# Reordering the start of the first feed-forward block: weight splits, Fourier tiles and block sums

## The diff under test

Three chunks of the first weight are summed and split ahead of the first transposes (`W1_CHUNK` gives the pairs of the others, with none in pair 3), behind the combination z22 and not before z21. The small spreading of the maxima over the partitions is earlier for the first weight. Tile 2 is combined in pair 0, tile 3 in pair 1 through `late_features`, and the batch-1 middle row comes in pair 1. The statistics, transposes and splits of stage 1's input come one pair later than in other stages (`late`). The four block sums of stage 0's input are on VectorE. The last two residual additions of a stage come at the end of pair 0 of the next, not at the start of pair 1.

```diff
-LATE = {2: 4, 3: 5}
+LATE = {1: 3, 2: 4, 3: 5}
+X_FIRST = {5: (1,), 6: (3,), 7: (5,)}, {6: (1,), 7: (4,)}
+X_SECOND = {4: (0,), 5: (2,), 6: (4,), 7: (6,)}, {5: (0,), 6: (2, 3), 7: (5, 6)}
+W1_CHUNK = {1: 3, 2: 4, 4: 5, 5: 6, 6: 7}
@@ TensorE, pair(n)
-                if n == 0:
-                    features(3)
...
-                if n == 0:
-                    pe.wait_ge(fix_done, 1)
-                    middle_row(1)
...
+                if n == 1:
+                    pe.wait_ge(de_done, HALF + 1)
+                    middle_row(1)
@@ TensorE, ahead of the pairs
-            sequence(range(4))
+            sequence(range(2))
             pe.wait_ge(id_in, 16)
             pe.wait_ge(ones_done, 1)
             spread_rows(0, 1)
-            sequence(range(4, 6))
+            sequence(range(2, 4))
             spread_back(0, 1)
-            sequence(range(6, F1_FIRST))
+            sequence(range(4, F1_FIRST))
             pe.wait_ge(wall_done, 1)
-            spread_rows(1, 2)
...
             features(0)
-            spread_back(1, 2)
             middle_row(0)
             features(1)
-            sequence(range(F1_FIRST, 14))
+            sequence(range(F1_FIRST, F1_FIRST + 1))
             pe.wait_ge(fix_done, 1)
+            spread_rows(1, 2)
+            sequence(range(F1_FIRST + 1, F1_FIRST + 3))
+            spread_back(1, 2)
+            sequence(range(F1_FIRST + 3, 14))
@@ ScalarE, pair(n)
-                if n == 0:
-                    q_rows(3)
...
-                if s == 0 and i < SLOTS - 2:
-                    up_hi(0, i + 2)
+                if n in W1_CHUNK:
+                    up_hi(0, W1_CHUNK[n])
@@ ScalarE, ahead of the pairs
-            for f in range(8):
+            for f in range(5):
                 y_columns(f)
...
             up_hi(0, 0)
+            y_columns(5)
+            y_columns(6)
+            up_hi(0, 1)
+            y_columns(7)
             y_columns(8)
             q_rows(0)
+            up_hi(0, 2)
             q_rows(1)
             for f in range(9, 12):
                 y_columns(f)
             deviation(0)
-            up_hi(0, 1)
@@ VectorE, new: x_sum(s, n), the same operations as on GpSimd
+                if n == 0:
+                    dve.wait_ge(ev_done, NT * s + 2)
+                    nc.vector.tensor_tensor(t1, b12, b11, ALU.subtract).then_inc(tt_done, 1)
...
@@ VectorE, pair(n)
-                if s > 0 and i == 1:
-                    add_residual(s - 1, 2)
-                    add_residual(s - 1, 3)
...
-                if n == 0:
-                    combine(3)
                 if n in LATE:
                     combine(LATE[n])
...
-                if s == 0 and 1 <= i < SLOTS - 1:
-                    up_lo(0, i + 1)
                 dve.wait_ge(p4_done, n + 1)
...
+                if n == 0:
+                    combine(2)
+                if n == 1:
+                    fix_row(1)
                 hidden_lo(n, 1)
...
+                if n in W1_CHUNK:
+                    up_lo(0, W1_CHUNK[n])
...
                 hidden_lo(n, 0)
+                if s > 0 and i == 0:
+                    add_residual(s - 1, 2)
+                    add_residual(s - 1, 3)
@@ VectorE, ahead of the pairs
+            up_lo(0, 0)
             largest(1, 5)
+            up_lo(0, 1)
             largest(1, 6)
             largest(1, 7)
             largest_of_all(1)
-            up_lo(0, 0)
+            combine(0)
+            fix_row(0)
+            combine(1)
             tops(1, 2)
-            combine(0)
-            combine(1)
             statistics(0, range(NT))
             walls(1, 2)
             row_scale(0)
             normalise(0, range(NT))
+            up_lo(0, 2)
+            x_sum(0, 0)
+            x_sum(0, 1)
+            x_lo(0, 0)
+            x_lo(0, 1)
+            x_sum(0, 2)
             power_of_two(1)
+            x_lo(0, 2)
+            x_sum(0, 3)
+            for k in range(3, 7):
+                x_lo(0, k)
             out_scale(0)
-            up_lo(0, 1)
-            for k in range(6):
-                x_lo(0, k)
-            down_lo(0, 0)
-            x_lo(0, 6)
-            combine(2)
@@ GpSimd
             up_sums(0, 0)
+            up_sums(0, 1)
...
+            up_sums(0, 2)
             add_rows(0)
             add_rows(1)
-            up_sums(0, 1)
-            for k in range(4):
-                x_sum(0, k)
-            up_sums(0, 2)
+            up_sums(0, 3)
             add_rows(2)
             add_rows(3)
-            up_sums(0, 3)
+            up_sums(0, 4)
             add_rows(4)
-            up_sums(0, 4)
+            up_sums(0, 5)
             add_rows(5)
-            up_sums(0, 5)
             up_sums(0, 6)
```

More of the change, by code:

```diff
@@ L498, in late_features @@
                 if sin == 1:
-                    pe.wait_ge(fix_done, B)
+                    pe.wait_ge(fix_done, B - (j == HALF))
                     pe.wait_ge(de_done, j)
@@ L566, in down @@
                     if s == 0:
-                        pe.wait_ge(de_done, HALF + 1)
+                        pe.wait_ge(de_done, HALF)
                     else:
@@ L585, in pair @@
                 before = n > 0
-                turning = s + 1 if s + 1 < STAGES and i in (3, 4) else None
-                at = 2 * (i - 3)
+                late = 1 if s == 0 else 0
+                turning = s + 1 if s + 1 < STAGES and i in (late + 3, late + 4) else None
+                at = 2 * (i - late - 3)
                 if n == 0:
                     pe.wait_ge(y_done, 16)
-                if n == 2 * PAIR:
-                    pe.wait_ge(ev_done, GROUPS * NT)
-                    spread_rows(2, 5)
                 product(n, a, A11, B11, False, p1_done)
@@ L599, in pair @@
                 product(n, chain[1 - n % 2], A12, B21, False, p2_done)
-                if n == 0:
-                    features(3)
                 pe.wait_ge(z21_out, n)
                 product(n, seventh[:, 0:HT], S3, T3, False, p7_done)
-                if n == 0:
-                    pe.wait_ge(fix_done, 1)
-                    middle_row(1)
                 if n in LATE:
                     late_features(LATE[n], 0)
+                if n == 2 * PAIR:
+                    pe.wait_ge(ev_done, GROUPS * NT)
+                    spread_rows(2, 5)
                 if before:
@@ L618, in pair @@
                 product(n, seventh[:, 0:HT], A22, T4, True, p4_done)
-                if n == 2 * PAIR:
-                    spread_back(2, 5)
                 if before:
@@ L624, in pair @@
                 product(n, a, S1, T1, True, p5_done)
+                if n == 2 * PAIR:
+                    spread_back(2, 5)
+                if n == 1:
+                    pe.wait_ge(de_done, HALF + 1)
+                    middle_row(1)
                 if turning is not None:
@@ L756, in q_rows @@
             def q_rows(j):
-                act.wait_ge(f2_done, (1, 2, 3, 4, 5, 7)[j])
+                act.wait_ge(f2_done, (1, 2, 3, 4, 6, 8)[j])
                 if j >= 2:
                     act.wait_ge(de_done, j - 1)
-                frm = bank[5 + 2 * (j % 2)] if j <= HALF else spare
+                frm = bank[5 + 2 * (j % 2)] if j < HALF else spare
                 nc.scalar.activation(Qs[j % 2], frm[:, 0:FQ], ACT.Copy).then_inc(q_done, 1)
@@ L823, in pair @@
                 if prep is not None:
-                    if i == 3:
+                    if i == late + 2:
+                        deviation(prep)
+                    if i == late + 3:
                         turned(prep, 0)
-                    if i == 4:
+                    if i == late + 4:
                         turned(prep, 2)
[L828 to L833, removed]
+                    for k in X_FIRST[late].get(i, ()):
+                        x_hi(prep, k)
                 act.wait_ge(p6_done, n + 1)
@@ L837, in pair @@
                 if prep is not None:
[L838 to L845, removed]
-                if s == 0 and i < SLOTS - 2:
-                    up_hi(0, i + 2)
+                    for k in X_SECOND[late].get(i, ()):
+                        x_hi(prep, k)
+                if n in W1_CHUNK:
+                    up_hi(0, W1_CHUNK[n])
                 if 1 <= n - PAIR * (GROUPS - 1) <= SLOTS:
@@ L860, in pair @@
                 hidden_hi(n, 0)
-                if prep is not None and i == 1:
-                    deviation(prep)
                 if s == 0 and i < SLOTS - 1:
@@ L1070, in combine @@
                     dve.wait_ge(addA, j - 1)
-                if j > HALF:
-                    dve.wait_ge(f2_done, 2 * j - 2)
-                p = (bank[4 + 2 * (j % 2)] if j <= HALF else spare)[:, 0:FQ]
+                if j >= HALF:
+                    dve.wait_ge(f2_done, 2 * j - 1)
+                p = (bank[4 + 2 * (j % 2)] if j < HALF else spare)[:, 0:FQ]
                 nc.vector.tensor_tensor(de[:, 0, :], p, Qs[j % 2], ALU.subtract)
@@ L1082, in combine, with fix_row @@
                 last.then_inc(addB, 1)
[L1083 to L1094, removed]
```

(65 more changed lines are left out.)

## The program it belongs to

```python
# attention with a decaying mask and a carried state -> x (2 x 768 x 512)
X = np.fft.fft(np.fft.fft(x, axis=1), axis=2)
u = x + np.real(X)
un = (u - mean(u)) / sqrt(var(u) + 1e-6)            # per row
y = u + np.maximum(un @ w_ch1, 0) @ w_ch2           # 512 -> 2048 -> 512
yn = (y - mean(y)) / sqrt(var(y) + 1e-6) * g_ln
out = y + np.maximum(yn @ v_ch1, 0) @ v_ch2
```

## The kernel as it stood

| | |
|---|---|
| median of 3 runs | 624.18 us (623.84 to 625.25) |
| profiled execution: its time | 626.46 us |
| profiled execution: span | 624.5 us |
| TensorE busy | 597.9 us (96%) |
| VectorE busy | 371.2 us (59%) |
| ScalarE busy | 242.4 us (39%) |
| GpSimd busy | 152.7 us (24%) |
| VectorE busy from 100 to 130 us | 27.63 of 30.00 us |
| TensorE busy from 130 to 160 us | 27.60 of 30.00 us, mean granted clock 0.88 |

### Profiler output for the unedited kernel

One profiled execution on the slowest core, in us unless ns is written; L12 is line 12 of the kernel. 1 busy time (PEld: TensorE's weight loads), 2 busy tenths in 40 slices (PEclk: granted clock), 3 DMA queues, 4 the chain that ended last, 5 costly groups with the idle time before them and its releaser, 6 DMA issues.

```text
span 624.5 us, 10866 instructions
## 1 busy us (share of the span) xinstructions
PE 597.9 (96%) x4143; PEld 407.7 (65%) x4143; DVE 371.2 (59%) x637; ACT 242.4 (39%) x488; POOL 152.7 (24%) x133
## 2 busy tenths in 40 slices
PE   8999899978989999999999999999999999999997
PEld 4898656745666666666666666576666666666664
DVE  2569948967678586556676888733345334433223
ACT  0332143643465432443356675234422344232231
POOL 1547644833532000110322763001000010000000
PEclk9999699979999999999999999999999999999999
DMA  8999780000000263331123231100001000010001
GB/s 243 392 382 382 274 243 1 1 2 1 0 2 1 76 162 102 101 102 44 60 68 99 71 116 54 34 2 1 1 26 44 1 2 1 0 68 1 1 2 68
DMA packets 41412, 50.43 MB, mean 81 GB/s; under 512 B 2442, under 2 KB 28690, under 8 KB 39956
## 3 DMA queue, kind: packets, MB, share of 16 engines
q1 hardware_dynamic: 39156, 45.05, 21.9%
q10 hardware_dynamic: 1728, 3.15, 1.3%
q0 software_dynamic: 480, 1.57, 0.9%
HBM read 43.46 MB, written 6.30 MB: 80 GB/s over the span
## 4 chain that ended last, share of the span: by engine, by line
PE 66%; DVE 11%; POOL 7%; issue 7%; DMA 5%; ACT 3%; SPq 1%; DVEq 0%; ACTq 0%; POOLq 0%
PE bank L572 30%; PE bank L552 26%; PE bank L472 4%; DMA arena<-attn 3%; PE bank L409 2%; DMA arena<-w 1%; PE bank L404 1%; DVE arena L1034 1%; PE bank L541 1%; POOL arena L1410 1%; DVE arena L1042 1%; DVE arena L1035 1%; DVE arena L1155 1%; POOL arena L1357 1%; POOL arena L1354 1%
## 5 line engine op out<-in xcount | busy, mean ns | idle before, releaser
L572 PE MATMUL bank<-arena 128*128 128x512 f16 x1152 | 288.2, 380 | 2.9 <-DVE arena L1163 2.0
L552 PE MATMUL bank<-arena 128*128 128x256 f16 x2016 | 262.6, 275 | 9.6 <-DVE arena L1204 6.7
L552 PEld LDWEIGHTS bank<-arena 128*128 128x128 f16 x2016 | 198.2, 99 | 85.0 <-DVE arena L1204 7.6
L572 PEld LDWEIGHTS bank<-arena 128*128 128x128 f16 x1152 | 112.7, 98 | 90.2 <-DVE arena L1163 2.6
L1155 DVE SCALAR_TENSOR_TENSOR arena<-arena 128x512 f16<-128x512 f32 x96 | 71.1, 741 | 76.4 <-ACT arena L804 76.3
L804 ACT ACTIVATE arena<-arena 128x512 f16<-128x512 f32 x96 | 60.4, 629 | 101.0 <-DVE arena L1204 95.6
L1198 DVE SCALAR_TENSOR_TENSOR arena<-bank,arena 128x256 f32<-128x256 f32 x48 | 20.2, 422 | 71.8 <-PE bank L552 71.8
L1367 POOL TENSOR_TENSOR arena<-arena 128x512 f32<-128x512 f32 x6 | 8.3, 1379 | 150.9 <-ACT arena L775 90.8
L1149 DVE TENSOR_TENSOR arena<-arena 128x512 f16<-128x512 f32 x42 | 35.5, 855 | 12.2 <-ACT arena L788 12.2
L859 ACT ACTIVATE arena<-bank 128x256 f32<-128x256 f32 x48 | 18.3, 382 | 58.2 <-PE bank L552 58.2
L968 DVE TENSOR_REDUCE arena<-arena 128x1 f32<-128x1024 f32 x32 | 38.3, 1209 | 0.0
(11 more groups left out here) (97 smaller groups left out, 556.7 us busy)
## 6 DMA issues: line engine op xcount, KB each, us to landing
arena<-w SPq DMA_DIRECT2D x48, 256.0 KB, 4.5
arena<-w SPq DMA_DIRECT2D x24, 512.0 KB, 3.8
arena<-attn SPq DMA_DIRECT2D x10, 1024.0 KB, 8.8
x_dram<-arena ACTq DMA_DIRECT2D x12, 256.0 KB, 6.5
out<-arena SPq DMA_DIRECT2D x12, 256.0 KB, 2.1
arena<-attn SPq DMA_DIRECT2D x4, 512.0 KB, 4.3
arena<-c SPq DMA_DIRECT2D x1, 1153.5 KB, 11.0
arena<-g SPq DMA_DIRECT2D x1, 514.0 KB, 12.6
```

The lines of the kernel that those rows point to most:

```text
L552: last = nc.tensor.matmul(bank_, wst[:, i, wx, w, kt, :], xs[s % 2][:, ux, x, kt, :], start=not started and k == 0, stop=k == 5, skip_grou ...
L572: last = nc.tensor.matmul(ops[t][:], hT[n % 2][:, half, hx, t * P:(t + 1) * P], wdn[:, i, wx, half * DM:(half + 1) * DM], start=first and ...
```

## Measured

Change in run time: -1.6%.

The changed kernel takes 613.96 us (median of four, 613.28 to 616.45) against 624.48 us for the kernel before: a ratio of 0.9838 with a 95% interval of 0.9808 to 0.9869, 10.5 us by the medians.

What follows compares the result with a forecast made beforehand. TensorE was taken to bound the kernel nearly everywhere, except between 110 and 182 us, where it waits mainly for VectorE. Gains of 2 us (pair 0) and 5.1 us (later pairs) made 7 us: 617.0 us, range 613.0 to 621.5.

Steps and rivals of the forecast that it cites:

- What holds TensorE: Between 110 and 182 us TensorE waits 6.7 us for VectorE's block combinations, 9.6 us together; with slow clock some 13 us.
- Ahead of and in pair 0: VectorE loses a chunk split but gains four block sums; of 4.3 + 1.4 + 2.4 us only 2 us come back.
- pair 0 would trickle: Seven low halves and four block sums on VectorE at 1.24 us each take 13.7 us, so pair 0 runs slowly.
- Pairs 1 to 7: Behind pair 0, the 2.4 us wait, the 1.5 us issue wait and 1.2 us of slow clock go, 5.1 us.
- The clock: TensorE runs at half speed after the long waits at 129 and 154 us, costing 2.4 + 1.2 us more.
- The way to the other side: Four sums, 5.0 us, delay the first pair, the clock falls, VectorE delays TensorE as before: 627 us; slower 0.07.

## Afterwards

### Why the prediction was right, and which terms were off

The forecast was 617.0 us, 7 us faster, within 613.0 to 621.5; measured were 613.96 us, 10.5 us faster by the medians. The direction, the stretch and the kind of cause were right; the split of the gain over its terms was not. The main cause is that TensorE hardly waits any more while the first weight is being split: its waits between 110 and 195 us fell from 10.3 to 3.6 us, all its idle time in the profiled executions from 26.6 to 18.3 us, and with the two longest waits went slow matmuls worth another 4.1 us.

**What holds TensorE.** Said to be VectorE's combinations behind tile work and weight splits. Shown: with three parts of the change undone (tile 3 in pair 0, block sums on GpSimd, splits ahead of the combination z21) the kernel took 621.67 us, against 615.13 for the changed kernel and 624.6 for the one before in the same comparison. These three parts are most of the gain. In executions of the same mean clock, 0.994, that is 617.4 us of span (one execution) against 610.3 to 611.9, and 618.9 to 619.8 before: some 6 of the 8 us between the two kernels. TensorE's waits from 60 to 330 us, read from one profile each, agree: 17.6 us before, 9.5 us in the changed kernel, and with a part of the change undone 12.7 (splits ahead of z21), 11.1 (tile 3 in pair 0), 10.9 (sums on GpSimd) and 17.1 us (all three). Singly, at that clock, the place of the splits is worth 3.3 us, tile 3's place about 1.6 and the sums' engine about 1.0; by medians (615.35, 614.76 and 614.38 us) none of them is told apart from the changed kernel. The other 2 us no run isolates, and their cause stays open. With all three parts undone the wait of 1.5 us that the profile puts down to issue stays away, so it belongs to the rest of the change; ahead of it, in the kernel before, ScalarE waited 4.86 us for GpSimd's sums of a weight chunk, which makes that chain likely and not shown. With one of the three early chunks moved into pair 0 the median rose by 1.1 us, inside the uncertainty.

**Ahead of and in pair 0: 2 us back of 4.3 + 1.4 + 2.4.** This term was far too small. The wait of 4.32 us became 0.52, the one of 1.4 went, and the slow stretch of 2.4 us went: 7.6 us. The step that failed was pricing seven low halves and four block sums at the old 1.24 us each, 13.7 us, and concluding that pair 0 would trickle. They took 0.62 to 0.69 us each, 7.2 us in all, since GpSimd is idle then. With GpSimd given nine useless sums in this stretch, the low halves took 1.15 us each, TensorE waited 4.0 us for them and the kernel took 619.15 us, 3.9 us more at equal mean clock: the trickle that was forecast. With only the block sums back on GpSimd the low halves took 1.12 us, but VectorE had four sums less, and the kernel took 614.38 us. The chunk split that VectorE was said to lose there it did not lose: chunk 2 stands where chunk 1 stood, and what left is the second weight's split of 1.74 us. The old duration held the neighbour's load in it, and the change moved that load.

**Pairs 1 to 7: 5.1 us go wholly.** This term was too large. The waits there were 2.36, 1.52 and 0.74 us, and they went, with 1.7 us of slow matmuls. But four new ones of 0.80, 0.80, 0.24 and 1.27 us came, for which the forecast had no term: net 1.5 us of waits, 3.2 us with the clock. VectorE's splits behind z22 end a little too late for the next pair. That it is order and not load is shown by the kernel with the split directly behind z22 and residual additions and normalisations grouped: the first three of the new waits are gone, and it takes 608.66 us, 0.9731 of before (0.9673 to 0.9789).

**Not in the sum.** The first products of pair 0 start 1.8 us sooner, at 114.37 and not 116.20 us, of which 1.1 us were there before the token transform began, where the change does nothing: matmuls behind the same wait of 2.85 us at 66 us ran slow for longer in that execution of the kernel before. The three terms make 7.6 + 3.2 + 1.8 = 12.6 of the 13.0 us between the two profiled executions. By the medians it is 10.5 us; the profiled execution of the kernel before was 2.3 us above its median.

**Luck.** That the time fell inside the range owes something to errors of opposite sign: with the first term right and the second as forecast the sum would have been 611.5 us (624.18 less 7.6 and 5.1), below the range.

**The clock.** Forecast as a part that goes with the waits, 3.6 us. With useless matmuls in two waits of the kernel before, the stretch behind the first went from 5.17 to 2.82 us and the median from 625.03 to 622.36 us, so the falls come from TensorE's idleness, and the term was right in kind and about right in size (2.7 us by this run, 4.1 us in the profile). The granted clock in 130 to 160 us was 0.88, a mixture of its levels of 1.2 and 2.4 GHz, and is 1.00 now. The Trainium skill, page "TensorE: Matmul & The Clock Gate", section "What's actually happening", says that activity is what releases the lower level; this trace agrees (5.17 against 2.82 us for 24 matmuls).

**The way to the other side** was that the four sums lie wholly on the path, with the clock falling again. They lie ahead of pair 0, at 2.8 us and not 5.0, but VectorE shed more: GpSimd's interference and the combinations of tile 3. The clock did not fall again.

### What to carry to other kernels

Before pricing an operation at its old duration, look at what the neighbouring engine does in the same stretch before and after the change; here the same instruction took 0.62 or 1.24 us, and a busy neighbour alone cost the changed kernel 3.9 us at equal mean clock. A piece of an engine's in-order work should stand behind the result that another engine waits for, but only if no third engine is held by that piece: the same move was worth 3.3 us at equal mean clock in the changed kernel, and alone in the kernel before it cost 9 us by the medians (634.68 against 626.01 us), where ScalarE's next split waited for it. Where single executions spread with the clock, compare executions of equal mean clock beside the medians, and count the clock that a removed wait gives back as its own term.

### What the runs showed of the hardware that was not expected

GpSimd at work makes a 128x512 operation of VectorE with two inputs from the on-chip buffer take 1.15 us and not 0.62 (16-bit output) or 1.10 and not 0.69 (32-bit output), and GpSimd pays as well: a 128x256 sum took it 0.72 us with no such operation beside it and 1.17 us with one. The granted clock was 0.50 to 0.63 in the stretches behind TensorE waits of 4.32, 3.93, 2.85 and 2.36 us, while a wait of 1.95 us in the kernel with tile 3 back in pair 0, and five of up to 1.7 us in the one with the splits ahead of z21, brought no fall.
